# A different instruction order on every engine for the attention stage of a three-stage kernel

**Profiler page.** How to read it: one execution, slowest core, us unless ns; L and a number is a source line. 1 busy time by engine, 2 the same in 40 slices (tenths; PEclk the granted TensorE clock), 3 DMA queues, 4 the chain that set the end, 5 groups by cost and what they waited for, 6 DMA issues and landing times.

```text
span 557.7 us, 10158 instructions
## 1 busy us (share of the span) xinstructions
PE 522.6 (94%) x3738; PEld 483.9 (87%) x3738; DVE 396.9 (71%) x609; ACT 355.6 (64%) x584; POOL 236.6 (42%) x195
## 2 busy tenths in 40 slices
PE   1797899999999999999999999999999999999985
PEld 0466788888788888899999999999999999999985
DVE  4898999999899967688238983039971179940592
ACT  7997978888888875785227862237851167632343
POOL 1064080716354452862556532345540475322341
PEclk9799999999999999999999999999999999999998
DMA  9707959190918374010011010120100120101002
GB/s 226 197 2 302 231 187 229 35 254 10 248 36 219 94 175 149 9 33 12 1 35 51 1 42 1 44 85 2 42 1 0 49 78 0 43 1 42 2 0 90
DMA packets 63227, 45.46 MB, mean 82 GB/s; under 512 B 51152, under 2 KB 58064, under 8 KB 62928
## 3 DMA queue, kind: packets, MB, share of 16 engines
q1 hardware_dynamic: 63184, 44.91, 28.0%
HBM read 35.40 MB, written 9.44 MB: 80 GB/s over the span
## 4 chain that ended last, share of the span: by engine, by line
PE 77%; DVE 10%; ACT 5%; issue 3%; DMA 2%; SPq 2%; POOL 0%; DVEq 0%; ACTq 0%
PE bank L628 17%; PE bank L630 17%; PE bank L629 17%; PE bank L399 6%; PE bank L387 5%; PE bank L427 3%; PE bank L409 3%; PE bank L450 3%; PE bank L432 2%; DMA im<-a_im_dram 2%; DVE gate L1702 2%; PE bank L476 2%; PE bank L639 1%; DVE tb L1315 1%; ACT qt L892 1%
## 5 line engine op out<-in xcount | busy, mean ns | idle before, releaser
L1651 DVE TENSOR_TENSOR x<-bank,xt 128x384 f32<-128x384 f32 x24 | 13.4, 558 | 90.5 <-PE bank L630 90.5
L1873 POOL TENSOR_TENSOR qq<-qq,ta 128x384 f32<-128x384 f32 x21 | 31.9, 1528 | 93.4 <-ACT ta L867 35.8
L1670 DVE SCALAR_TENSOR_TENSOR gate<-x,cw,gate 128x384 f32<-128x384 f32 x72 | 56.4, 840 | 0.0
L1900 POOL TENSOR_TENSOR ul<-x,uh 128x384 fp32r<-128x384 f32 x24 | 23.9, 1016 | 73.5 <-ACT uh L1129 73.5
L399 PEld LDWEIGHTS bank<-qt,kt 96*128 96x128 f32 x384 | 47.2, 191 | 6.6 <-issue 3.4
L399 PE MATMUL bank<-qt,kt 96*128 96x128 f32 x384 | 50.8, 278 | 1.4 <-issue 1.4
L628 PE MATMUL bank<-wtrh,zch 128*128 128x384 f32 x144 | 48.3, 335 | 0.1
L629 PE MATMUL bank<-wtil,zsh 128*128 128x384 f32 x144 | 48.1, 334 | 0.0
L630 PE MATMUL bank<-wtih,zsl 128*128 128x384 f32 x144 | 48.1, 334 | 0.0
L629 PE MATMUL bank<-wtrl,zch 128*128 128x384 f32 x144 | 48.1, 334 | 0.0
L628 PE MATMUL bank<-wtih,zsh 128*128 128x384 f32 x144 | 48.1, 334 | 0.0
(11 more groups left out here) (193 smaller groups left out, 1647.8 us busy)
## 6 DMA issues: line engine op xcount, KB each, us to landing
kk<-k_dram SPq DMA_DIRECT2D x8, 576.0 KB, 5.2
qq<-q_dram SPq DMA_DIRECT2D x8, 576.0 KB, 7.2
vv<-v_dram SPq DMA_DIRECT2D x8, 576.0 KB, 6.4
x_dram<-gate SPq DMA_DIRECT2D x16, 288.0 KB, 4.4
xt<-x_dram SPq DMA_DIRECT2D x4, 1152.0 KB, 5.6
re<-a_re_dram SPq DMA_DIRECT2D x7, 576.0 KB, 3.8
im<-a_im_dram SPq DMA_DIRECT2D x7, 576.0 KB, 4.9
wtr<-w_tr_dram SPq DMA_DIRECT2D x1, 2304.0 KB, 9.9
```

The costliest lines, as they stand in the source:

```text
L1670: nc.vector.scalar_tensor_tensor(half(gatec, i), x2c[:, m, th * TH + n:th * TH + n + TH], cw[:, m, n:n + 1], half(gatec, i), ALU.mult, ALU ...
L1873: last = nc.gpsimd.tensor_tensor(qq[:, hs, 0, :], qq[:, hs, 0, :], one(ta, c), ALU.mult)
```

**Timings so far.**

| what | value |
|---|---|
| median of 3 runs | 560.9 us (559.88 to 561.37) |
| profiled execution: its own time, its span | 559.58 us, 557.7 us |
| TensorE matmul busy | 522.6 us (94%) |
| VectorE busy | 396.9 us (71%) |
| ScalarE busy | 355.6 us (64%) |
| GpSimd busy | 236.6 us (42%) |
| attention stage, by its last transpose of k | ends near 232 us |
| TensorE waits for a sum's angle from ScalarE (L469) | 14.6 us in all, 11.0 us the longest |

**Computes.**

```python
def _attn_ref(q, k, v, a_re, a_im):
    mag = np.sqrt(a_re * a_re + a_im * a_im)
    scale = np.minimum(mag, 0.999) / (mag + 1e-06)
    a_re_n, a_im_n = (a_re * scale, a_im * scale)
    ...
    for t in range(S):
        ar, ai = (a_re_n[:, :, t, :, None], a_im_n[:, :, t, :, None])
        new_re = ar * S_re - ai * S_im
        new_im = ar * S_im + ai * S_re
        kv = np.einsum('bhd,bhe->bhde', k[:, :, t], v[:, :, t])
        S_re, S_im = (new_re + kv, new_im)
        y[:, :, t] = np.einsum('bhd,bhde->bhe', q[:, :, t], S_re)
...
# _moe_ref, per batch
    theta = x @ w_theta
    cos_t, sin_t = (np.cos(theta), np.sin(theta))
    y = einsum(w_tok_r, x * cos_t) + einsum(w_tok_i, x * sin_t)
    u = x + y
    x = u + np.maximum(u @ w_ch, 0.0)
...
# _moe2_ref: causal 5-tap convolution, sigmoid gate
    out = sigmoid(conv(x)) * (x @ w_val) @ w_out
```

**Modification.** The attention stage does the same arithmetic with another order on each engine. In `first()`, TensorE puts all angle sums of the first batch ahead of the first scores. In each slot it starts with the state product and the scores of the half batch's first chunk, and the sums of the next half batch stand between groups of scores and outputs. The rounding step of an angle moves from VectorE to ScalarE in the slots. The copies of the outputs out of PSUM (`copy_x`) move from ScalarE to VectorE in the slots, and two of the three `copy_k` of VectorE in a slot move to ScalarE. The first loads are reordered, with separate semaphores for the real and the imaginary part, and the second half batch's gates are loaded ahead of q and k. A few waits are added where the new order needs them. The lists of ScalarE, VectorE and GpSimd in `first()` are reordered as well and are left out here.

```diff
--- before.py
+++ after.py
@@ -486,50 +497,50 @@
             def first():
                 pe.wait_ge(const, 6)
                 cumulate_angles(0, 0, 0)
+                cumulate_logs(0, 0, 0)
                 cumulate_angles(0, 0, 1)
-                cumulate_logs(0, 0, 0)
                 cumulate_logs(0, 0, 1)
                 cumulate_angles(0, 0, 2)
                 cumulate_logs(0, 0, 2)
                 transposes(0, 0, 0)
                 cumulate_angles(0, 1, 0)
+                state_step(0, 0)
+                cumulate_angles(0, 1, 1)
                 transposes(0, 0, 1)
                 transposes(0, 0, 2)
-                state_step(0, 0)
+                transposes(0, 0, 3)
                 chunk_decays(0, 0)
-                cumulate_angles(0, 1, 1)
+                cumulate_angles(0, 1, 2)
+                state_step(0, 1)
+                transposes(0, 1, 0)
+                transposes(0, 1, 1)
+                scores(0, 0, 0)
+                transposes(0, 1, 2)
                 cumulate_logs(0, 1, 0)
-                scores(0, 0, 0)
-                transposes(0, 0, 3)
-                cumulate_angles(0, 1, 2)
-                transposes(0, 1, 0)
+                scores(0, 0, 1)
                 cumulate_logs(0, 1, 1)
-                transposes(0, 1, 1)
-                transposes(0, 1, 2)
-                scores(0, 0, 1)
-                cumulate_logs(0, 1, 2)
                 outputs(0, 0, 0)
                 transposes(0, 1, 3)
-                scores(0, 1, 0)
                 outputs(0, 0, 1)
                 transposes(0, 2, 0)
-                state_step(0, 1)
+                cumulate_logs(0, 1, 2)
                 transposes(0, 2, 1)
+                scores(0, 1, 0)
+                transposes(0, 2, 2)
                 scores(0, 1, 1)
-                transposes(0, 2, 2)
+                state_step(0, 2)
                 outputs(0, 1, 0)
-                chunk_decays(0, 1)
+                outputs(0, 1, 1)
                 transposes(0, 2, 3)
                 scores(0, 2, 0)
-                outputs(0, 1, 1)
+                chunk_decays(0, 1)
+                scores(0, 2, 1)
                 transposes(0, 3, 0)
-                transposes(0, 3, 1)
-                scores(0, 2, 1)
-                transposes(0, 3, 2)
-                state_step(0, 2)
-                transposes(0, 3, 3)
                 outputs(0, 2, 0)
                 outputs(0, 2, 1)
+                transposes(0, 3, 1)
+                transposes(0, 3, 2)
+                transposes(0, 3, 3)
 
             def count_good():
 
...
@@ -542,49 +553,48 @@
                 if not stage_b:
                     last_slot(b, first)
                     return
+                state_step(b, first)
+                scores(b, first, 0)
                 transposes(b, first + 1, 0)
                 if stage_b:
                     cumulate_angles(*stage_b, 0)
-                state_step(b, first)
                 transposes(b, first + 1, 1)
-                scores(b, first, 0)
-                if stage_b:
+                scores(b, first, 1)
+                if stage_b:
+                    cumulate_logs(*stage_b, 0)
                     cumulate_angles(*stage_b, 1)
+                outputs(b, first, 0)
                 transposes(b, first + 1, 2)
                 if stage_b:
-                    cumulate_logs(*stage_b, 0)
+                    cumulate_logs(*stage_b, 1)
+                    cumulate_angles(*stage_b, 2)
                 transposes(b, first + 1, 3)
-                if stage_b:
-                    cumulate_angles(*stage_b, 2)
-                    cumulate_logs(*stage_b, 1)
-                scores(b, first, 1)
-                outputs(b, first, 0)
+                transposes(b, first + 2, 0)
                 if stage_b:
                     cumulate_logs(*stage_b, 2)
+                outputs(b, first, 1)
                 scores(b, first + 1, 0)
-                transposes(b, first + 2, 0)
+                scores(b, first + 1, 1)
+                state_step(b, first + 1)
+                outputs(b, first + 1, 0)
+                outputs(b, first + 1, 1)
                 transposes(b, first + 2, 1)
-                outputs(b, first, 1)
-                state_step(b, first + 1)
-                if stage_b:
-                    chunk_decays(*stage_b)
                 transposes(b, first + 2, 2)
-                outputs(b, first + 1, 0)
-                scores(b, first + 1, 1)
-                scores(b, first + 2, 0)
-                transposes(b, first + 2, 3)
-                outputs(b, first + 1, 1)
                 if r == 0:
                     state_step(b, first + 2)
                 if stage_b:
+                    chunk_decays(*stage_b)
+                transposes(b, first + 2, 3)
+                scores(b, first + 2, 0)
+                if stage_b:
                     transposes(stage_b[0], stage_b[1] * CP, 0)
                 scores(b, first + 2, 1)
                 if stage_b:
                     transposes(stage_b[0], stage_b[1] * CP, 1)
-                    transposes(stage_b[0], stage_b[1] * CP, 2)
                 outputs(b, first + 2, 0)
                 outputs(b, first + 2, 1)
                 if stage_b:
+                    transposes(stage_b[0], stage_b[1] * CP, 2)
                     transposes(stage_b[0], stage_b[1] * CP, 3)
 
             def last_slot(b, first):
...
@@ -867,6 +880,14 @@
                 nc.scalar.activation(chunk(ta, c), sums, ACT.Exp).then_inc(e_done, 1)
                 nc.scalar.activation(chunk(tb, c), sums, ACT.Exp, scale=-1.0).then_inc(e_done, 1)
 
+            def round_angle(b, r, j):
+
+                c = r * CP + j
+                act.wait_ge(f_ps, b * NC + c + 1)
+                if is_first(b, r) and j == 0:
+                    act.wait_ge(rmin_done, 1)
+                nc.scalar.activation(chunk(re, c), bF[:, 0:C], ACT.Identity, bias=bias[:, 2:3]).then_inc(rnd_done, 1)
+
             def absolutes(b, r, j=None):
 
                 act.wait_ge(frac_done, b * NC + CP * (r + 1) if j is None else j + 1)
...
@@ -1043,44 +1060,46 @@
                 if not stage_b:
                     last_slot(b, first)
                     return
-                copy_q(b, first + 1, 0)
                 if stage_b:
                     inverse_magnitude(*stage_b)
                     log_denominator(*stage_b)
+                copy_q(b, first + 1, 0)
+                if stage_b:
+                    round_angle(*stage_b, 0)
                 if stage_a:
                     log_re(*stage_a)
                 copy_q(b, first + 1, 1)
+                if stage_b:
+                    decays(*stage_b, 0)
+                    round_angle(*stage_b, 1)
                 if stage_a:
                     inverse_re(*stage_a)
-                if stage_b:
-                    decays(*stage_b, 0)
+                copy_k(b, first + 1, 0)
+                if stage_b:
                     decays(*stage_b, 1)
+                    round_angle(*stage_b, 2)
+                copy_k(b, first + 1, 1)
+                if stage_b:
+                    decays(*stage_b, 2)
                     absolutes(*stage_b)
-                copy_k(b, first + 1, 1)
-                if stage_b:
-                    decays(*stage_b, 2)
+                copy_q(b, first + 2, 0)
+                if stage_b:
                     angle_tables()
                     sine(*stage_b)
-                copy_q(b, first + 2, 0)
-                copy_x(b, first)
+                    cosine(*stage_b)
                 copy_q(b, first + 2, 1)
-                if stage_b:
-                    cosine(*stage_b)
+                copy_k(b, first + 2, 0)
                 if stage_a:
                     angle(*stage_a)
-                copy_k(b, first + 2, 1)
-                copy_x(b, first + 1)
+                    gate_tables()
+                    log_tangent(*stage_a)
+                if stage_b:
+                    copy_q(stage_b[0], stage_b[1] * CP, 0)
+                    copy_q(stage_b[0], stage_b[1] * CP, 1)
                 if stage_a:
                     high_angle(*stage_a)
                 if stage_b:
-                    copy_q(stage_b[0], stage_b[1] * CP, 0)
-                if stage_a:
-                    gate_tables()
-                    log_tangent(*stage_a)
-                if stage_b:
-                    copy_q(stage_b[0], stage_b[1] * CP, 1)
-                copy_x(b, first + 2)
-                if stage_b:
+                    copy_k(stage_b[0], stage_b[1] * CP, 0)
                     copy_k(stage_b[0], stage_b[1] * CP, 1)
                 if not stage_a:
                     high_wth()
...
@@ -1315,16 +1337,24 @@
                 nc.vector.scalar_tensor_tensor(piece(tb, r, j), piece(ta, r, j), LOG_CAP, piece(tb, r, j), ALU.min,
                                                ALU.subtract).then_inc(lm_done, 1)
 
-            def fractions(b, r, j):
+            def round_angle(b, r, j):
 
                 c = r * CP + j
```

(208 more changed lines are left out.)

69 lines of the change are left out of this document (27 added, 42 removed).

**Effect.** The kernel after takes 569.38 us (median, 565.83 to 573.25) against 560.88 us before: 8.5 us slower. Its profiled execution took 570.09 us.

What follows compares the result with a forecast made beforehand. The prediction took TensorE as nearly the bound of the attention stage, with only its idle time to win: 2 us from five periods and about 2 us from the start-up, 4 us less in sum, 557.0 us (range 552.5 to 562.0).

Steps and rivals of the forecast that it cites:

- What bounds the stage: Attention stage: TensorE nearly the bound, floor about 25.5 us per half batch; 0.4 us won from each of five periods.
- VectorE and ScalarE evened by moved work: Steady slots: VectorE fuller than ScalarE (24.75 against 21.90 us); moving three roundings, two k copies and three output copies evens them.
- Cosines come earlier: Slow periods: cosines come earlier, but k's product stands no earlier on VectorE, so the gate-load chain (6.07 us) stays in part.
- The start-up: Before 63 us: TensorE idles 3.9 us in the interleave of sums and scores; half, about 2 us, should go.
- The strongest way to the other side: Angle chain waits behind ScalarE's long gate operations, about 0.5 us per six half batches, no start-up gain: 564 us; slower 0.20.

**Why the prediction was wrong.**

The forecast was 557.0 us, faster with a chance of 0.63; the kernel came out at 569.38 us, 8.5 us slower (ratio 1.0155, 1.0117 to 1.0193), outside the range of 552.5 to 562.0.

**The main cause.** In each slot the new order puts VectorE's second state decay right behind the sine product of q, at the time when GpSimd runs the sine product of k (3.6 to 4.6 us). The decay reads two SBUF tensors, and while GpSimd's instruction runs it is held: in four of six slots it takes 2.98 or 2.99 us instead of 0.55 us, and it ends 0.41 us after GpSimd's. The cosine product of q, which TensorE's transposes need, stands behind it. With a single wait added that lets GpSimd start the product only after the decay, everything else new kept, the decay took 0.54 or 0.55 us in five of six slots and the kernel 557.43 us (ratio to before 0.9968, 0.9944 to 0.9992): 12 us less than the change as made, or 10.5 us by the two ratios. The Trainium skill, page "SBUF — State Buffer", section "Who interferes with whom", says that a VectorE instruction with two SBUF inputs contends with a GpSimd instruction that reads SBUF, through an exclusive lock. By that rule the decay, the sine and the cosine products can be held and the copies and sums with a PSUM operand cannot. The trace agrees on which instructions: with the decay moved behind the cosine product, the cosine product took 3.67 us instead of 1.34 in four slots and the kernel 568.34 us, while a copy out of PSUM took its 0.68 us beside the running product (105.78 us, kernel before). On who is held it is mixed: a sine product of q that started 0.78 us after GpSimd's product took its free 1.34 us.

**What bounds the stage: right.** The prediction took TensorE as nearly the bound and 0.4 us as what each steady period could win. Without the hold the six periods fell from 158.68 to 155.80 us, 0.5 us each. The bound was read rightly. That the size came out close has some luck in it, as the prediction derives the 0.4 us from no row; the change as made did not collect it.

**VectorE and ScalarE evened by moved work: the step that failed.** The prediction summed busy time (24.75 against 21.90 us) and took a moved operation for a relief. It did not ask what each VectorE operation meets on GpSimd in its new place. The trace of before held the sign. In its start-up the decay already stands between the two products, beside GpSimd's sine product (44.85 to 48.66 us), and takes 2.99 us:

```profile
44.81 1.36 DVE L1357 TENSOR_TENSOR qq<-qq,re 128x1152 f32<-128x1152 f32 x1 [1.01 <-ACT re L881]
46.08 2.99 DVE L1405 TENSOR_TENSOR st<-stn,dc 96x384 f32<-96x384 f32 x1
```

In its slots the sine product of q takes 2.14 us where 1.34 is its free time, as it starts beside an earlier GpSimd product, and a copy from PSUM stands behind it when the long product (L1881) begins:

```profile
103.71 2.14 DVE L1357 TENSOR_TENSOR qq<-qq,re 128x1152 f32<-128x1152 f32 x1 [0.89 <-POOL qq L1873]
105.78 0.68 DVE L1375 COPY kt<-bank 96x512 f32<-96x512 f32 x1
...
103.64 0.99 POOL L1863 TENSOR_TENSOR kk<-kk,tb 128x384 f32<-128x384 f32 x1
104.80 3.55 POOL L1881 TENSOR_TENSOR kk<-kk,re 128x1152 f32<-128x1152 f32 x1 [0.16 <-POOL kk L1863]
```

Until GpSimd is done, VectorE there has operations with a PSUM operand and two very small ones; the one of these with two SBUF inputs (128x1) is held too, for 0.52 us. The new order lost that shelter. The moved copies were not the main cause: with the three output copies of each slot back on ScalarE the kernel still took 570.23 us, and the decay was held in all six slots.

**Cosines come earlier: true of ScalarE, lost on VectorE.** ScalarE starts the cosine 1.07 us after the sine, where before it was 2.50 us. The product of q that uses it started 4.65 us after the sine product (107.42 to 112.07), against 5.18 us before (103.71 to 108.89) and 1.73 us without the hold (132.80 to 134.53). So most of what the new order could win here went into the hold.

**The clock: missing from the sum.** In the six periods before, the granted clock is 1.00. After, it is 0.91, 0.94 and 0.94 in three of them, which is 30.77 x 0.09 + 28.98 x 0.06 + 29.74 x 0.06 = 6.3 us of full-rate time. TensorE was busy for 158.71 us in these periods instead of 152.80: so of the 10.69 us that the periods grew, 5.9 us are TensorE taking longer for the same work and 4.8 us are more idle time. The clock fell to 0.50, that is 1.2 of 2.4 GHz, after single waits of TensorE: twice after 1.57 us for the cosine product behind the held decay, once after 1.46 us for an output copy that the change had moved to VectorE, and once in the start-up after 1.77 us, which reached into the first period. It did not fall after every such wait: 1.21 us for the cosine product, and 1.46 us for the copy in the kernel with the wait on GpSimd, were not followed by it. With six extra transposes a slot in the wait for the cosine product the kernel took 565.22 us instead of 569.38 us although TensorE had more to do, and no wait in its slots was followed by a lower clock; one more decay escaped the hold in that execution, so part of the 4.2 us can be that. The Trainium skill, page "TensorE: Matmul & The Clock Gate", section "What's actually happening", describes a gate that sets the clock by how busy the engine has just been; the trace agrees in direction. So a large part of the loss is paid through the clock, and most of it follows from the hold: with the hold gone, no period had a clock under 1.00.

**The start-up: a gain of 2 us that no run shows.** In the profiled execution the first half batch's outputs ended 1.2 us earlier (59.18 against 60.40 us). But five more kernels with the same start-up were profiled, and there these outputs ended near 59.4, 59.4, 60.2, 61.6 and 61.6 us, three earlier than before and two later. The new start-up has its own wait of 1.8 us for a cosine product behind a held decay, with the clock at 0.50 behind it. With the slots put back to the old order and the start-up kept new, the kernel took 560.18 us (ratio 1.0014, 0.9991 to 1.0037), so nothing measurable of it reaches the end.

**The strongest way to the other side: right side, wrong mechanism.** 564 us were named, from roundings delayed on ScalarE. The angle sums show no such wait on TensorE in the six periods; the waits were for the cosine product (5.4 us) and the output copies (3.8 us) on VectorE.

**What stays open.** The four runs of the kernel after spread over 7.4 us, and one of its six slots escaped the hold and took 25.34 us, less than any before. Whether the spread is the number of slots that escape, or the clock, was not tried. Nor was the hold priced with the clock kept full, and why the sine product of q is not held where the decay behind it is was not found.

**What to carry to other kernels.**

Before moving a VectorE operation, look at what GpSimd runs at its new place: if both its inputs are in SBUF, its price there can be the rest of GpSimd's instruction (2.98 instead of 0.55 us here), and everything behind it in VectorE's order pays as well. Put operations with a PSUM operand next to long GpSimd instructions, or hold the GpSimd instruction back by one wait (557.43 against 569.38 us here). On a nearly full TensorE, a new wait of about 1.5 us can bring a stretch at half clock behind it (here three times in six slots, 3.4 us each), which costs about as much again; and do not credit evened busy sums as time won.

**What was unexpected of the hardware.**

- A wait added on GpSimd, the least busy of the four engines, made the kernel 12 us faster than the change as made.
- The sine product of q itself passes beside GpSimd's product: in three slots of the kernel after it started 0.21 to 0.78 us behind it (once at 78.99 against 78.21 us) and took its free 1.34 us, and GpSimd's product took 4.04 to 4.62 us instead of 3.55. The VectorE product with two SBUF inputs behind it is then held to the end of GpSimd's. So in one such pair GpSimd gives way first and VectorE next.
- One swapped pair of operations on VectorE in the kernel before cost 41.6 us (601.38 us), with the granted clock at 0.85 in a period.
